# Nine instead of four half-units of the second layer's weight sums made during attention, in paired places

### What is the reference?

```python
def _attn_ref(q, k, v, omega):
    def phi(x):
        h = np.einsum('bhsd,md->bhsm', x, omega) - np.sum(x * x, axis=-1, keepdims=True) / 2.0
        return np.exp(h - np.max(h, axis=-1, keepdims=True)) / np.sqrt(m)
    q_p, k_p = phi(q * scale), phi(k * scale)
    kv, z = np.einsum('bhsm,bhsd->bhmd', k_p, v), np.sum(k_p, axis=2)
    return np.einsum('bhsm,bhmd->bhsd', q_p, kv) / (np.einsum('bhsm,bhm->bhs', q_p, z)[..., None] + 1e-06)

def _moe_ref(x, w_in, w_out):
    h = x @ w_in
    return (h * np.clip(h + 3.0, 0.0, 6.0) / 6.0) @ w_out

def _moe2_ref(x, w_in, w_out):
    h = x @ w_in
    return (h / (1.0 + np.exp(-1.702 * h))) @ w_out
```

### What was edited?

Nine half-units instead of four are made during attention. They stand at blocks 20, 20, 24, 24, 28, 28, 36, 40 and 44, so the first six come in pairs, each pair with one member in the old place (the last batch's columns of `X`) and one in the columns of the running chunk. GpSimd makes only the sums, one half ahead of the block; ScalarE and VectorE make the high and low parts at the end of the block; the load is issued three halves ahead of the block, the store one half after its start. The other 23 half-units come every 4/3 halves from half 96 on, where they came every 3/2 halves and, for the last seven, every 3 halves. The last is loaded at half 125 and stored at half 130, where it was loaded at half 146 and stored at half 153. Evacuations of a chunk wait for the stores from its columns.

```diff
 AFTER = {"u2": 1, "11": 2, "u3": 3, "22": 4, "21": 5, "12": 6}
-EARLY_PREP = 4
-LAST_PREP = 25
+EARLY_BLOCKS = (20, 20, 24, 24, 28, 28, 36, 40, 44)
+EARLY_PREP = len(EARLY_BLOCKS)
+LAST_COLUMNS, CHUNK_COLUMNS = 4, 5
...
         load_w = [sem(f"load_w{i}") for i in range(W_SLOTS)]
-        load_prep = [sem(f"load_prep{i}") for i in range(5)]
-        stored_prep = [sem(f"stored_prep{i}") for i in range(5)]
+        load_prep = [sem(f"load_prep{i}") for i in range(6)]
+        stored_prep = [sem(f"stored_prep{i}") for i in range(6)]
         prep_added = sem("prep_added")
...
-            v = u - EARLY_PREP
-            return 30 + 8 * u if v < 0 else 6 * J + v * 3 // 2 if u < LAST_PREP else 8 * J + 3 * (u - LAST_PREP)
-        def preps_at(half, early, late_by):
-            return [u for u in range(PREPS) if half == prep_half(u) + (early if u < EARLY_PREP else late_by + 2 * (u >= LAST_PREP and late_by > 2))]
+            return 6 * J + (u - EARLY_PREP) * 4 // 3
...
-            return [u for u in preps_at(half, late_by, late_by) if u >= EARLY_PREP]
+            return [u for u in range(EARLY_PREP, PREPS) if half == prep_half(u) + late_by]
+        def early_preps_at(half, after_block):
+            return [u for u, n in enumerate(EARLY_BLOCKS) if half == 2 * n + after_block]
+        def early_loads_at(half):
+            return [u for u, n in enumerate(EARLY_BLOCKS) if half == 2 * n - 3]
...
-            return (u - EARLY_PREP) % 4 if u >= EARLY_PREP else 4
+            if u >= EARLY_PREP:
+                return (u - EARLY_PREP) % 4
+            return LAST_COLUMNS if EARLY_BLOCKS[u] in EARLY_BLOCKS[u + 1:] else CHUNK_COLUMNS
...
-            return u + 1 if u < EARLY_PREP else (u - EARLY_PREP) // 4 + 1
+            return sum(1 for v in range(u + 1) if stage_of(v) == stage_of(u))
+        def uses_before(n, place):
+            return sum(1 for v in range(EARLY_PREP) if stage_of(v) == place and EARLY_BLOCKS[v] < n)
+        def uses_in_all(place):
+            return sum(1 for v in range(PREPS) if stage_of(v) == place)
...
             if u < EARLY_PREP:
-                raw, sums, high, sums_high = (x_at(k, TOKENS - S, 512) for k in range(KC))
+                token = TOKENS - S if stage_of(u) == LAST_COLUMNS else STARTS[EARLY_BLOCKS[u] // J]
+                raw, sums, high, sums_high = (x_at(k, token, 512) for k in range(KC))
             else:
...
                 s = stage_of(u)
-                if u == 0:
+                if s == LAST_COLUMNS:
                     sp.wait_ge(w_ready, ITEMS)
+                elif s == CHUNK_COLUMNS:
+                    chunk = EARLY_BLOCKS[u] // J
+                    sp.wait_ge(x_hi_ready, x_highs_to(chunk, KC - 1))
+                    sp.wait_ge(x_ready, x_highs_to(chunk, KC - 1))
                 elif u == EARLY_PREP:
...
                     weights(j)
-                for u in preps_at(g, 4, 5):
+                for u in early_preps_at(g, 1) + late_preps_at(g, 5):
                     store_combos(u)
-                for u in preps_at(g, 0, 0):
+                for u in early_loads_at(g) + late_preps_at(g, 0):
                     load_raw(u)
...
-            def early_combos(u):
-                raw, sums_u, high, sums_high = stage(u)
-                nc.gpsimd.tensor_copy(high, raw[:, 0:3 * P]).then_inc(prep_high, 1)
-                pool.wait_ge(prep_added, 4 * u + 4)
-                nc.gpsimd.tensor_copy(sums_high, sums_u).then_inc(prep_high, 1)
-            def early_lows(u):
-                raw, sums_u, high, sums_high = stage(u)
-                pool.wait_ge(prep_high, 2 * u + 1)
-                nc.gpsimd.tensor_tensor(raw[:, 0:3 * P].bitcast(F32R), raw[:, 0:3 * P], high.bitcast(F32), ALU.subtract).then_inc(prep_low, 1)
-                pool.wait_ge(prep_high, 2 * u + 2)
-                nc.gpsimd.tensor_tensor(sums_u.bitcast(F32R), sums_u, sums_high.bitcast(F32), ALU.subtract).then_inc(prep_low, 1)
             def x_first_sums():
...
                     square_rows(a + 2, KQ)
-                for u in preps_at(g, 2, 2):
+                for u in early_preps_at(g, -1) + late_preps_at(g, 2):
                     prepare(u)
-                    if u < EARLY_PREP:
-                        early_combos(u)
-                        early_lows(u)
                 if g == 2 * (LAST1 + 11):
...
                 if a == PAIRS - PPB and half == 0 and h == 0:
-                    act.wait_ge(stored_prep[4], 64 * EARLY_PREP)
+                    act.wait_ge(stored_prep[LAST_COLUMNS], 64 * uses_in_all(LAST_COLUMNS))
                 nc.scalar.activation(x_at(k, token, HALF, h * D, (h + 1) * D), bank[h * D:(h + 1) * D, 0:HALF], ACT.Copy)
...
                     act.wait_ge(acc_done, (c + 1) * (KC - 1))
-                    act.wait_ge(stored_prep[3], 64 * uses_of(PREPS - 1))
+                    act.wait_ge(stored_prep[3], 64 * uses_in_all(3))
                     nc.scalar.activation(rows_1[:, 0:WIDE], acc[0][:], ACT.Copy, scale=1.0 / 6.0).then_inc(evac_act, 2)
                     return
+                if uses_before((c + 1) * J, CHUNK_COLUMNS) > 0:
+                    act.wait_ge(stored_prep[CHUNK_COLUMNS], 64 * uses_before((c + 1) * J, CHUNK_COLUMNS))
                 for m in range(0, KC, 2):
...
                     if c == 0:
-                        for u in range(PREPS - 3, PREPS):
-                            act.wait_ge(stored_prep[stage_of(u)], 64 * uses_of(u))
+                        for place in range(3):
+                            act.wait_ge(stored_prep[place], 64 * uses_in_all(place))
                 elif name == "31":
...
                         moves(a, 1)
+                for u in early_preps_at(2 * n, 0):
+                    high_plain(u)
+                    high_sums(u)
                 if n - LAST1 - 12 in (0, 1):
...
                     dve.wait_ge(out_done, (c + 1) * J)
-                    dve.wait_ge(stored_prep[3], 64 * uses_of(PREPS - 1))
+                    dve.wait_ge(stored_prep[3], 64 * uses_in_all(3))
                     nc.vector.tensor_scalar(rows_1[:, WIDE:2 * WIDE], acc[1][:], 1.0 / 6.0, None, ALU.mult).then_inc(evac_dve, 2)
                     return
+                if uses_before((c + 1) * J, CHUNK_COLUMNS) > 0:
+                    dve.wait_ge(stored_prep[CHUNK_COLUMNS], 64 * uses_before((c + 1) * J, CHUNK_COLUMNS))
                 for m in range(1, KC, 2):
...
                     x_low(0, n - LAST1 - 12)
+                for u in early_preps_at(2 * n, 0):
+                    low_plain(u)
+                    low_sums(u)
                 if n in (1, 2):
```

### Where does the old version spend its time?

How to read it: one execution, slowest core, us unless ns; L and a number is a source line. 1 busy time by engine, 2 the same in 40 slices (tenths; PEclk the granted TensorE clock), 3 DMA queues, 4 the chain that set the end, 5 groups by cost and what they waited for, 6 DMA issues and landing times.

```text
span 887.9 us, 13928 instructions
## 1 busy us (share of the span) xinstructions
PE 872.6 (98%) x5029; PEld 789.1 (89%) x5029; DVE 619.8 (70%) x951; ACT 423.0 (48%) x866; POOL 219.4 (25%) x300
## 2 busy tenths in 40 slices
PE   9999999999999999999998989999999999999998
PEld 8988788888887888888887879999999999999998
DVE  6867776867668765665555467888747898477773
ACT  6866565654545454544444444335423355233432
POOL 2856655235433220032453340000000000000000
PEclk9999999999999999999999999999999999999999
DMA  8635554354544333117999996778897777887771
GB/s 265 187 100 147 137 163 93 83 116 107 136 108 86 67 76 68 28 48 225 296 271 283 308 287 210 255 263 255 278 301 258 252 264 258 292 272 253 256 261 70
DMA packets 186323, 170.53 MB, mean 192 GB/s; under 512 B 87824, under 2 KB 148368, under 8 KB 186256
## 3 DMA queue, kind: packets, MB, share of 16 engines
q1 hardware_dynamic: 164832, 167.00, 62.2%
q10 hardware_dynamic: 21424, 2.65, 2.0%
HBM read 128.52 MB, written 34.08 MB: 183 GB/s over the span
## 4 chain that ended last, share of the span: by engine, by line
PE 86%; DVE 5%; DMA 4%; SPq 2%; issue 1%; ACT 1%; ACTq 1%; POOL 1%; DVEq 0%; POOLq 0%
PE acc L1043 9%; PE acc L1044 9%; PE acc L1045 9%; PE acc L1101 6%; PE acc L1109 5%; PE acc L1108 5%; PE hid L1008 5%; PE hid L984 5%; PE hid L1009 5%; PE att L1043 4%; PE att L1044 4%; PE att L1045 4%; PE att L923 3%; PE att L886 3%; DMA stage<-w_raw 2%; DMA combos<-stage 1%
## 5 line engine op out<-in xcount | busy, mean ns | idle before, releaser
L1101 PE MATMUL acc<-g_hi,w_out_hi 128*128 128x512 f32 x256 | 101.1, 395 | 1.5 <-DVE g_lo L1657 1.5
L1008 PE MATMUL hid<-x_hi,w_in_hi 128*128 128x512 f32 (+1 forms) x252 | 98.1, 389 | 0.5 <-DVE R L1652 0.5
L1109 PE MATMUL acc<-g_hi,w_out_lo 128*128 128x512 f32 x252 | 98.2, 390 | 0.0
L1108 PE MATMUL acc<-g_lo,w_out_hi 128*128 128x512 f32 x252 | 98.1, 389 | 0.0
L984 PE MATMUL hid<-x_lo,w_in_hi 128*128 128x512 f32 (+1 forms) x252 | 95.5, 379 | 0.0
L1009 PE MATMUL hid<-x_hi,w_in_lo 128*128 128x512 f32 (+1 forms) x252 | 95.3, 378 | 0.0
L1344 ACT ACTIVATE g<-G 128x768 fp32r<-128x768 f32 x72 | 61.0, 848 | 70.7 <-PE acc L1045 38.1
L1652 DVE SCALAR_TENSOR_TENSOR R<-R,hid 128x512 f32<-128x512 f32 (+1 forms) x63 | 40.9, 649 | 65.0 <-ACT R L1263 65.0
L1700 DVE TENSOR_TENSOR g<-G,g 128x768 fp32r<-128x768 f32 x72 | 68.1, 955 | 24.8 <-ACT g L1344 24.8
L1263 ACT ACTIVATE R<-hid 128x512 f32<-128x512 f32 (+1 forms) x63 | 36.1, 573 | 94.5 <-PE hid L984 82.2
L1043 PE MATMUL acc<-xhi,ring_hi 128*128 128x384 f32 x192 | 64.2, 335 | 0.3 <-DVE G L1709 0.3
(11 more groups left out here) (278 smaller groups left out, 2261.8 us busy)
## 6 DMA issues: line engine op xcount, KB each, us to landing
ring_hi<-combos SPq DMA_DIRECT2D x134, 512.0 KB, 4.3
ring_lo<-combos SPq DMA_DIRECT2D x34, 512.0 KB, 4.2
combos<-stage SPq DMA_DIRECT2D x56, 256.0 KB, 3.6
combos<-stage SPq DMA_DIRECT2D x56, 192.0 KB, 3.5
stage<-w_raw SPq DMA_DIRECT2D x28, 256.0 KB, 3.3
out_t<-X SPq DMA_DIRECT2D x12, 384.0 KB, 5.7
X<-w_in SPq DMA_DIRECT2D x16, 256.0 KB, 3.0
X<-w_out SPq DMA_DIRECT2D x16, 256.0 KB, 3.2
```

The lines of the kernel that those rows point to most:

```text
L1008: nc.tensor.matmul(bank, w_hi[0][:, at], x_hi[:, k, x0:x0 + t], start=(k == 0), stop=False)
L1101: nc.tensor.matmul(bank, w_hi[1][:, at], g_hi[:, g, 0:t], start=(s == 0), stop=False)
L1108: nc.tensor.matmul(bank, w_hi[1][:, at], g_lo[:, g, 0:t], start=False, stop=False)
L1109: last = nc.tensor.matmul(bank, w_lo[1][:, at], g_hi[:, g, 0:t], start=False, stop=(s == J - 1))
```

### How fast was the old version?

| | before |
|---|---|
| median of three runs | 886.62 us |
| profiled execution, from first to last instruction | 887.9 us |
| PE (TensorE) busy | 872.6 us, 98% |
| DVE (VectorE) busy | 619.8 us, 70% |
| ACT (ScalarE) busy | 423.0 us, 48% |
| POOL (GpSimd) busy | 219.4 us, 25% |
| moved by DMA | 170.53 MB, mean 192 GB/s |

### Did it help?

The edit cost 3.8% of the run time.

The changed kernel takes 919.58 us (median of four runs, 916.83 to 921.48), where the kernel before takes 886.49 us (also four runs). The ratio is 1.0377, with a 95% interval of 1.0355 to 1.0398: 33 us slower. The profiled execution has a span of 917.4 us against 887.9 us, 29.5 us more. The span of an execution is about 2 us shorter than its timed value (917.4 against 919.42 us for the one profiled here), so the profiled execution of the kernel before would be timed at about 890 us, an estimate: it is some 3.5 us slower than the median one, not 1.3 us, and that is why the spans differ by less than the medians. What the trace of the kernel before shows as lost is therefore probably more than the median execution loses.

A forecast was written before the change was run, and what follows sets the result against it. TensorE was taken to bound the kernel nearly everywhere. Gains of 3.5 + 2.3 us less 1.5 us made 4.3 us, about 882.3 us; a little for the tighter pace gave 882.8 us, range 878.5 to 887.5 us.

The forecast's parts named there:

- the tighter pace: Blocks 48 to 64: a half-unit every 4/3 halves would need 327 GB/s, over 312 seen; forecast raised from 882.3 to 882.8 us.
- The other side: Blocks 52 to 64: full DMA queues hold VectorE, gates late, TensorE idle 0.5 us a block (6 us); about 889 us.
- The slow clock: Blocks 52 to 64, in the slower case: TensorE's clock falls again after its waits, within about 889 us.
- its 3.5 us: Last chunk, 488.1 to 524 us: TensorE's loss of 3.5 us goes almost whole when seven half-units leave.
- the 4.6 us of waiting and half speed: Last chunk's start: 3.0 us evacuation wait plus 1.6 us from half speed; half counted as won, 2.3 us.
- The work beside attention: During attention: nine times 0.55 + 0.68 us more VectorE work, about 11 us, charged as 1.5 us of TensorE waits.
- the 8.1 us to be won: Around the last chunk: most that could be won, 3.5 + 3.0 + 1.6 us of TensorE idling or running slowly.

### Why was the prediction wrong?

A half-unit is one load of raw weights into a buffer called a stage, the sums and the high and low parts made there, and the four stores that free the stage; a half is half a block of the first layer, 2.8 us at full speed. The main cause of the measured outcome: at a pace of one half-unit per 4/3 halves, the load of raw weights into a stage stands in SyncE's program directly behind the stores that free that stage. SyncE waits for their landing at each of 19 reuses, 56.8 us in all, and issues nothing meanwhile. Half-units come 5.75 us apart instead of 3.76, VectorE waits in program order for the weights with the gates of the first layer behind it, and TensorE waits 29.0 us for VectorE. With only the load moved one half later, at the same pace and with the same bytes and stages, the kernel took 885.2 us instead of 919.6; with the old pace but the store moved directly ahead of the load it took 912.5 us, against 888.1 us at the old pace alone.

Point by point:

- The prediction weighed the tighter pace by bandwidth alone: 291 GB/s times 9/8 is 327, more than the 312 GB/s seen at a full share, so some loss at the border of the last chunk. This step failed twice. The bandwidth was there: with a fifth stage 334 GB/s flowed from 420 to 440 us while TensorE was busy without a break, and the trace of the kernel before already had 347 GB/s, from 482 to 484 us. And the cost lay in the order of the queue, which the prediction never looked at: how many halves lie between a store and the load that waits for it. The diff says it (load at 0, store at 5, reuse at 5.33 instead of 6), and the chain of waits of the kernel before said how thin the margin was: from 461 to 480 us it ran through SyncE's issues and the landings of a store and a load.
- The other side was named, but with the wrong mechanism and size: TensorE standing still 0.5 us a block, for 889 us. Measured were single waits of up to 5.3 us and one of 8.6 us for the evacuation, since a queue that falls behind by 2 us at each half-unit is not caught up while the half-units last.
- The slow clock was part of that sentence and came: the same products took 8.0 us more of busy time. The granted clock was 0.83 from 440 to 460 us, a stretch in which TensorE was busy 15.1 of 20 us, and full again from 540 us on. The Trainium skill (Perfetto Trace Analysis, Matmul Optimizations) says that the engine scales its power with its use and that products should follow each other without gaps. The trace agrees: 0.83 over these 20 us with gaps, and 1.00 over the same 20 us in the kernel with five stages, where TensorE had none.
- The last chunk would win its 3.5 us almost whole: right. With five stages TensorE was busy 36.00 of 36.00 us from 488 to 524 us, and the changed kernel itself shows no gap from 520 to 560 us.
- Half of the 4.6 us of waiting and half speed at the border of that chunk would go: too much. Even with five stages TensorE waited 3.2 us for the evacuation (3.0 before), and half speed followed (a granted clock of 0.50 from 484 to 488 us). The late load was gone, as hoped, but GpSimd's sums for the second layer had moved up to this border, and beside them two subtractions of VectorE took 4.2 us instead of about 1.0; that these 3.3 us are the wait was not tested.
- The work beside attention would cost 1.5 us: wrong, it cost nothing that shows. Over 40 to 383 us TensorE was idle 1.6 us before and 0.7 us after (1.6 to 2.5 us in the edits of the changed kernel, which have the same nine early half-units), and VectorE was busy 246.3 us instead of 242.5, though nine pairs of low parts were added.
- The forecast of 882.8 us lies near the 882.5 us measured once the wait is gone, with a fifth stage. That is in part luck: the gain in the last chunk was read rightly, but the 2.3 us expected at its border did not come, and the 1.5 us charged beside attention and the 0.5 us for the tighter pace did not show, so that these errors nearly cancel. The profiled execution from which the 8.1 us to be won were read was, besides, some 3.5 us slower than the median one.

The Trainium skill (DMA: Bandwidth & Descriptors, Anatomy of one DMA — SWDGE (gpsimd) path) says that DMA engines do not wait on semaphores and that the issuing sequencer does so before it dispatches. The trace agrees: SyncE issued nothing between 441.6 and 444.7 us, while it waited for stores to land. The Trainium skill (Perfetto Trace Analysis, Optimization Strategy) also says that gaps that repeat can mean too few buffers. A fifth buffer did remove them (882.5 us), but so, nearly, did moving the load without one (885.2 us).

### What carries over to other kernels?

When a schedule of loads and stores on one in-order queue is tightened, first count for each buffer the steps between the store that frees it and the load that reuses it. If the two become neighbours, every step pays the landing of a store, here 3.0 us of standing still in the mean, and everything else on that queue pays with it. All engines and the DMA engines growing idle together was the mark of such a chain here; the cure is the order of the queue or one more buffer, not fewer bytes. Bandwidth that was seen is not bandwidth that is the limit.

### What did the runs show of the hardware?

A DMA share of about 1.0 was no ceiling. The kernel before moved 291 GB/s at 0.97, and the same kind of traffic reached 334 GB/s at 1.10 with no wait of TensorE beside it.

VectorE's subtraction of 128x384 elements takes 0.56 us at the median, but 2.11 us when GpSimd runs a subtraction of 128x768 elements. Both are seen in the changed kernel with its late half-units back at the old pace of 3/2 halves, first GpSimd, then VectorE:

```profile
489.00 1.84 POOL L823 TENSOR_TENSOR x_sum<-X 128x768 f32<-128x768 f32 x1
490.92 2.00 POOL L825 TENSOR_TENSOR X<-X 128x768 f32<-128x768 f32 x1
```

```profile
489.15 2.11 DVE L1687 TENSOR_TENSOR stage<-stage 128x384 fp32r<-128x384 f32 x1 [0.88 <-POOL stage L815]
491.18 2.02 DVE L1665 TENSOR_TENSOR g_lo<-R,g_hi 128x256 fp32r<-128x256 f32 x1
```

Each of the two VectorE instructions ends 0.3 to 0.4 us after the GpSimd one beside it. The Trainium skill (SBUF — State Buffer, SBUF: two separate sides) says that the two engines share a pair of ports which one instruction holds to its end. The trace agrees in the times of end; no run took GpSimd's sums away. Without them the two instructions would take about 0.56 and 0.42 us, so they stand for up to some 3 us around the border of the last chunk, in the changed kernel and its edits; in the kernel before the same pair ran at 520 us, inside that chunk. How much of that TensorE would get back was not measured.
